# Where the sums of squares are added, how the last groups are cut, and when the norms are taken

**Profile.** How to read it: one execution, slowest core, us unless ns; L and a number is a source line. 1 busy time by engine, 2 the same in 40 slices (tenths; PEclk the granted TensorE clock), 3 DMA queues, 4 the chain that set the end, 5 groups by cost and what they waited for, 6 DMA issues and landing times.

```text
span 1159.4 us, 14285 instructions
## 1 busy us (share of the span) xinstructions
PE 1150.3 (99%) x5166; PEld 965.2 (83%) x5166; DVE 550.3 (47%) x762; ACT 531.7 (46%) x819; POOL 210.5 (18%) x175
## 2 busy tenths in 40 slices
PE   8999999999999999999999999999999999999998
PEld 7788888888888888888988888888888888888888
DVE  6875656655656556555534333333333333333333
ACT  6765555555555555555534333333333333333332
POOL 0100453443232232232403000000000000000000
PEclk9999999999999999999999999999999999999999
DMA  9710022021011011011010110101101010000000
GB/s 358 267 41 1 1 78 78 1 77 37 1 37 38 1 36 36 0 33 37 1 37 14 55 37 1 37 1 36 36 0 36 0 36 27 9 32 0 19 19 14
DMA packets 21102, 46.48 MB, mean 40 GB/s; under 512 B 1856, under 2 KB 3904, under 8 KB 20800
## 3 DMA queue, kind: packets, MB, share of 16 engines
q1 hardware_dynamic: 20480, 45.36, 11.1%
q10 hardware_dynamic: 576, 0.52, 0.1%
HBM read 33.56 MB, written 12.32 MB: 40 GB/s over the span
## 4 chain that ended last, share of the span: by engine, by line
PE 97%; DMA 1%; DVE 1%; ACT 0%; issue 0%; SPq 0%; DVEq 0%
PE bank L700 19%; PE bank L701 19%; PE bank L702 19%; PE y_psum L700 13%; PE y_psum L701 13%; PE y_psum L702 13%; PE bank L707 2%; DMA qk_raw<-k 1%; DMA qk_raw<-q 0%; PE y_psum L821 0%; PE y_psum L822 0%; DVE sq_sum L543 0%; DVE sq_sum L550 0%; ACT qk_sq L387 0%; DVE q_rnorm L595 0%; DVE win_lo L557 0%
## 5 line engine op out<-in xcount | busy, mean ns | idle before, releaser
L702 PE MATMUL y_psum<-hidden_hi,wo_lo 128*128 128x512 f32 (+1 forms) x672 | 258.5, 385 | 0.0
L700 PE MATMUL y_psum<-hidden_hi,wo_hi 128*128 128x512 f32 (+1 forms) x672 | 258.5, 385 | 0.0
L701 PE MATMUL y_psum<-hidden_lo,wo_hi 128*128 128x512 f32 (+1 forms) x672 | 258.4, 385 | 0.0
L624 DVE SCALAR_TENSOR_TENSOR bank<-bank,act_out 128x512 f32<-128x512 f32 (+1 forms) x192 | 131.4, 684 | 201.7 <-ACT act_out L430 201.7
L635 DVE TENSOR_TENSOR hidden<-bank,act_out 128x512 f32<-128x512 f32 (+1 forms) x144 | 97.9, 680 | 267.2 <-PE bank L702 263.1
L430 ACT ACTIVATE act_out<-bank 128x512 f32<-128x512 f32 (+1 forms) x192 | 113.2, 589 | 185.7 <-PE bank L702 181.0
L444 ACT ACTIVATE hidden_hi<-hidden 128x512 fp32r<-128x512 f32 (+1 forms) x144 | 90.0, 625 | 225.4 <-DVE hidden L635 225.4
L308 POOL TENSOR_TENSOR x_lo<-x_raw,x_hi 128x512 fp32r<-128x512 f32 (+1 forms) x48 | 60.4, 1280 | 535.6 <-ACT x_hi L402 528.8
L441 ACT ACTIVATE act_out<-bank 128x512 f32<-128x512 f32 (+1 forms) x144 | 85.0, 590 | 149.5 <-PE bank L702 149.4
L639 DVE TENSOR_TENSOR hidden_lo<-hidden,hidden_hi 128x512 fp32r<-128x512 f32 (+1 forms) x144 | 98.8, 686 | 111.2 <-ACT hidden_hi L444 111.2
L701 PE MATMUL bank<-x_lo,w_hi 128*128 128x512 f32 (+1 forms) x384 | 147.8, 385 | 0.0
(11 more groups left out here) (99 smaller groups left out, 1274.6 us busy)
## 6 DMA issues: line engine op xcount, KB each, us to landing
x_raw<-vT SPq DMA_DIRECT2D x11, 512.0 KB, 5.2
normalised_x<-y SPq DMA_DIRECT2D x11, 512.0 KB, 3.1
x_raw<-normalised_x SPq DMA_DIRECT2D x11, 512.0 KB, 4.2
outT<-y SPq DMA_DIRECT2D x11, 512.0 KB, 3.0
qk_raw<-q SPq DMA_DIRECT2D x9, 512.0 KB, 8.3
qk_raw<-k SPq DMA_DIRECT2D x9, 512.0 KB, 9.7
win_raw<-w_in SPq DMA_DIRECT2D x4, 512.0 KB, 11.0
qk_raw<-w_out SPq DMA_DIRECT2D x2, 1024.0 KB, 13.0
```

What stands on the lines that cost most here:

```text
L624: dve.scalar_tensor_tensor(out=pre, in0=pre, scalar=0.0, in1=act_out[:, f % 2, 0:w], op0=ALU.max, op1=ALU.mult).then_inc(hidden_done, 1)
L700: pe.matmul(out, left[0], right[0], start=start, stop=False)
L701: pe.matmul(out, left[0], right[1], start=False, stop=False)
L702: return pe.matmul(out, left[1], right[0], start=False, stop=stop)
```

**Old kernel.**

| what | value |
|---|---|
| time, median of 3 runs | 1161.64 us (1161.35 to 1162.31) |
| profiled execution, its own time | 1161.39 us |
| span of the profile | 1159.4 us |
| TensorE (PE) busy, matmuls | 1150.3 us, 99% of the span |
| VectorE (DVE) busy | 550.3 us, 47% |
| ScalarE (ACT) busy | 531.7 us, 46% |
| GpSimd (POOL) busy | 210.5 us, 18% |
| TensorE's share of the chain that ended last | 97% |

**Task.**

```python
qn = q / (np.linalg.norm(q, axis=1, keepdims=True) + 1e-06)   # q, k, v: 6016 tokens x 256
kn = k / (np.linalg.norm(k, axis=1, keepdims=True) + 1e-06)   # norms over the tokens
s = kn.transpose(0, 2, 1) @ qn / tau                          # 256 x 256
a = np.exp(s - s.max(-1, keepdims=True))
a /= a.sum(-1, keepdims=True) + 1e-09
x = v @ a
h = np.maximum(x @ w_in, 0.0)                                 # 256 -> 2048
x = h * h @ w_out                                             # 2048 -> 256
xn = x / np.sqrt(np.mean(x * x, -1, keepdims=True) + 1e-06) * rms_g
g = xn @ w_gate                                               # 256 -> 1536
out = (g / (1.0 + np.exp(-g)) * (xn @ w_val)) @ w_out2        # 1536 -> 256
```

**Patch.** The nine last groups of four blocks become seven of four and five of 2, 2, 2, 1 and 1, the five in two of the slots, each with a semaphore of its own. Squares of groups 7, 9 and 11 are added by GpSimd into the sum in SBUF; those of the other groups up to 13 by VectorE into a second sum, in PSUM. VectorE then folds the second sum into the first, halves it, adds three of the last groups, halves again, and adds the last two. Six groups (still 12 blocks) are held, and the norms come after the first two of them in row 0. The transposes of row 0 stand ahead of the last three groups of row 1. TensorE multiplies ones by ones six times at its start. ScalarE takes one square root at its start, and three of the splits of w_in and those of v move to later places on ScalarE and VectorE.

```diff
--- before.py
+++ after.py
@@ -23,12 +23,17 @@
 
 BLOCKS = TOKENS // P
 GROUP = 4
-SIZES = [1, 1, 1, 1, 2, 2, 3] + [GROUP] * 9
+SIZES = [1, 1, 1, 1, 2, 2, 3] + [GROUP] * 7 + [2, 2, 2, 1, 1]
 K_APART = 4
 GROUPS = len(SIZES)
 FIRST = [sum(SIZES[:g]) for g in range(GROUPS)]
 QK_SLOTS = 6
-HELD = 3
+ENDING = 5
+FULL = GROUPS - ENDING
+PLACE = [(g % QK_SLOTS, 0) for g in range(FULL)] + [(2, 0), (2, 2), (3, 0), (3, 2), (3, 3)]
+ON_POOL = (7, 9, 11)
+HELD, HELD_FIRST = 6, 2
+WARM_UP = 6
 
 LAG1, LAG2 = 3, 2
 BANKS = 4
@@ -161,6 +166,8 @@
 
         small_loaded, constants_set = sem("small_loaded"), sem("constants_set")
         qk_loaded = [sem(f"qk_loaded{i}") for i in range(QK_SLOTS)]
+        end_loaded = [sem(f"end_loaded{i}") for i in range(ENDING)]
+        pool_summed, psum_cleared = sem("pool_summed"), sem("psum_cleared")
         win_loaded = [sem(f"win_loaded{i}") for i in range(FF1 // TILE)]
         wo1_loaded = [sem(f"wo1_loaded{i}") for i in range(2)]
         qk_squared, sq_summed, sq_folded, group_scored = sem("qk_squared"), sem("sq_summed"), sem("sq_folded"), sem("group_scored")
@@ -194,6 +201,19 @@
         PIECE_TILES = len(pieces) // PIECES_AT_ONCE
         UNROLLED = (PIECE_TILES + 2) // 2
 
+        def group(g):
+            slot, at = PLACE[g]
+            return slot, slice(at, at + SIZES[g])
+
+        def group_loaded(g):
+            return (qk_loaded[g % QK_SLOTS], 32 * (g // QK_SLOTS + 1)) if g < FULL else (end_loaded[g - FULL], 32)
+
+        sum_psum = y_psum[:, :, :, :].rearrange("p a c n -> p (a c n)").rearrange("p (s b d) -> p s b d", s=2, b=GROUP)
+
+        def sums_before(g):
+
+            return sum(1 for i in range(g) if i not in ON_POOL)
+
         def known(n, below):
 
             return isinstance(n, int) and n < below
@@ -204,14 +224,16 @@
         @block.sync
         def _(sp):
             def load_group(g):
-                n, slot = SIZES[g], g % QK_SLOTS
+                slot, to = group(g)
                 if g >= QK_SLOTS:
-                    sp.wait_ge(group_scored, g - QK_SLOTS + 1)
-                    sp.wait_ge(qk_squared, g - QK_SLOTS + 1)
-                at = slice(FIRST[g], FIRST[g] + n)
-                sp.dma_start(qk_raw[:, slot, 0, 0:n, :], q_blocks[:, at, :]).then_inc(qk_loaded[slot], 16)
+                    user = g if g < FULL else FULL + slot - 2
+                    sp.wait_ge(group_scored, user - QK_SLOTS + 1)
+                    sp.wait_ge(qk_squared, user - QK_SLOTS + 1)
+                at = slice(FIRST[g], FIRST[g] + SIZES[g])
+                loaded, _ = group_loaded(g)
+                sp.dma_start(qk_raw[:, slot, 0, to, :], q_blocks[:, at, :]).then_inc(loaded, 16)
                 if g >= K_APART:
-                    sp.dma_start(qk_raw[:, slot, 1, 0:n, :], k_blocks[:, at, :]).then_inc(qk_loaded[slot], 16)
+                    sp.dma_start(qk_raw[:, slot, 1, to, :], k_blocks[:, at, :]).then_inc(loaded, 16)
 
             def load_x(source, t, n, buf):
 
@@ -244,8 +266,8 @@
                 sp.dma_start(win_raw[:, :, at], w_in.rearrange("(c p) n -> p c n", p=P)[:, :, at]).then_inc(win_loaded[cut], 16)
             load_x(vT_t, 0, 0, 0)
             load_x(vT_t, 1, 1, 1)
-            sp.wait_ge(group_scored, GROUPS - 4)
-            sp.wait_ge(qk_squared, GROUPS - 4)
+            sp.wait_ge(group_scored, FULL - 2)
+            sp.wait_ge(qk_squared, FULL - 2)
             for half in range(2):
                 at = slice(half * F1 * D // 2, (half + 1) * F1 * D // 2)
                 sp.dma_start(wo1_raw[:, at], w_out1[:, at]).then_inc(wo1_loaded[half], 16)
@@ -294,11 +316,16 @@
             pool.memset(eps_col[:, :], RMS_EPS).then_inc(constants_set, 1)
             pool.memset(minus_half_eps[:, :], -0.5 * RMS_EPS).then_inc(constants_set, 1)
             pool.memset(three_halves[:, :], 1.5).then_inc(constants_set, 1)
-            pool.memset(sq_sum[:, :, :, :], 0.0).then_inc(constants_set, 1)
+            pool.memset(sq_sum[:, :, :, :], 0.0).then_inc(pool_summed, 1)
             pool.memset(identity[:, :], 0.0).then_inc(constants_set, 1)
-            pool.wait_ge(constants_set, 6)
+            pool.wait_ge(constants_set, 5)
             pool.affine_select(out=identity[:, :], in_=identity[:, :], compare_op=ALU.not_equal, fill=1.0,
                                base=0, pattern=[[-1, P]], channel_multiplier=1).then_inc(constants_set, 1)
+            for n, g in enumerate(ON_POOL):
+                pool.wait_ge(qk_squared, g + 1)
+                pool.wait_ge(pool_summed, n + 1)
+                pool.tensor_tensor(sq_sum[:, :, :, :], sq_sum[:, :, :, :], qk_sq[:, g % 2, :, :, :],
+                                   ALU.add).then_inc(pool_summed, 1)
 
             def x_low(t, n, buf):
 
@@ -379,18 +406,24 @@
             for g in range(K_APART):
                 at = slice(FIRST[g], FIRST[g] + SIZES[g])
                 act.dma_start(qk_raw[:, g, 1, 0:SIZES[g], :], k_blocks[:, at, :]).then_inc(qk_loaded[g], 16)
+            act.wait_ge(constants_set, 6)
+            act.activation(k_norm[:, 0:1], eps_col[:, :], ACT.Sqrt)
             for g in range(GROUPS):
-                n, slot = SIZES[g], g % QK_SLOTS
-                act.wait_ge(qk_loaded[slot], 32 * (g // QK_SLOTS + 1))
-                if g >= 2:
-                    act.wait_ge(sq_summed, g - 1)
-                act.activation(qk_sq[:, g % 2, :, 0:n, :], qk_raw[:, slot, :, 0:n, :], ACT.Square).then_inc(qk_squared, 1)
-            for cut in range(CUTS):
+                n = SIZES[g]
+                slot, at = group(g)
+                act.wait_ge(*group_loaded(g))
+                if g - 2 in ON_POOL:
+                    act.wait_ge(pool_summed, ON_POOL.index(g - 2) + 2)
+                elif g >= 2:
+                    act.wait_ge(sq_summed, sums_before(g - 1))
+                act.activation(qk_sq[:, g % 2, :, 0:n, :], qk_raw[:, slot, :, at, :], ACT.Square).then_inc(qk_squared, 1)
+
+            def win_high(cut):
                 at = slice(cut * TILE, (cut + 1) * TILE)
                 act.wait_ge(win_loaded[cut], 16)
                 act.activation(win_hi[:, :, at], win_raw[:, :, at], ACT.Copy).then_inc(win_hi_done, 1)
 
-
+            win_high(0)
             act.wait_ge(norms_ready, 1)
             act.activation(k_norm[:, :], k_norm_psum[:, 0:DC], ACT.Sqrt).then_inc(norms_rooted, 1)
             act.activation(q_norm[:, :], q_norm_psum[:, 0:D], ACT.Sqrt).then_inc(norms_rooted, 1)
@@ -401,14 +434,17 @@
                 act.wait_ge(x_loaded[buf], 16 * (i + 1))
                 act.activation(x_hi[:, buf, :, 0:w], x_raw[:, buf, :, 0:w], ACT.Copy).then_inc(x_hi_done, 1)
 
-            x_high(0, 0, 0, 0)
-            x_high(0, 1, 1, 1)
+            win_high(1)
+            win_high(2)
             for c in range(DC):
                 act.wait_ge(max_ready, c + 1)
                 act.activation(expd[:, c, :], score[:, c, :], ACT.Exp, bias=minus_max[:, c:c + 1], scale=k_rnorm[:, c:c + 1],
                                accum_out=row_sum[:, c:c + 1]).then_inc(exp_done, 1)
                 act.wait_ge(attn_turned, c + 1)
                 act.activation(attnT_hi[:, :, c * P:(c + 1) * P], attnT_psum[c], ACT.Copy).then_inc(attnT_hi_done, 1)
+                if c == 0:
+                    win_high(3)
+                    x_high(0, 0, 0, 0)
 
 
             for n in range(W1_PARTS):
@@ -487,7 +523,7 @@
                     step1(t, f, width(t))
                     if not first:
                         norm_part(t - 1, f, 1 - buf)
-                    if f == 7 and not first:
+                    if f == 7:
                         if isinstance(t, int) and t == TILES - 1:
                             x_high(TILES // 2, TILES, 0, 0)
                         else:
@@ -534,22 +570,36 @@
 
         @block.vector
         def _(dve):
-            dve.wait_ge(constants_set, 7)
-            for g in range(GROUPS):
+            dve.memset(sum_psum, 0.0).then_inc(psum_cleared, 1)
+            dve.wait_ge(psum_cleared, 1)
+
+            def add_squares(g, total):
                 n = SIZES[g]
                 dve.wait_ge(qk_squared, g + 1)
-                if g > 0:
-                    dve.wait_ge(sq_summed, g)
-                dve.tensor_tensor(sq_sum[:, :, 0:n, :], sq_sum[:, :, 0:n, :], qk_sq[:, g % 2, :, 0:n, :],
+                if sums_before(g) > 0:
+                    dve.wait_ge(sq_summed, sums_before(g))
+                dve.tensor_tensor(total[:, :, 0:n, :], total[:, :, 0:n, :], qk_sq[:, g % 2, :, 0:n, :],
                                   ALU.add).then_inc(sq_summed, 1)
-            half = GROUP // 2
-            while half:
-                dve.wait_ge(sq_summed, GROUPS)
-                if half < GROUP // 2:
-                    dve.wait_ge(sq_folded, 1)
-                dve.tensor_tensor(sq_sum[:, :, 0:half, :], sq_sum[:, :, 0:half, :], sq_sum[:, :, half:2 * half, :],
-                                  ALU.add).then_inc(sq_folded, 1)
-                half //= 2
+
```

(53 more changed lines are left out.)

**Outcome.** Change in run time: +0.88%.

| kernel | time, median | ratio to before, 95% interval |
|---|---|---|
| before | 1161.64 us | 1 |
| after | 1171.91 us (1171.07 to 1172.43) | 1.0088 (1.0076 to 1.01) |

The account below looks back on a forecast made before the run. Up to 50 us a chain from loads through sums to norms bounds the kernel, then TensorE; sums near 48 plus norms, held instructions and transposes put weight products near 57, before near 49.8: 1168.5 us, range 1164.6 to 1171.5.

Parts of the forecast that it names:

- the chain through the shared square buffer: ScalarE and GpSimd, groups 7 to 13: three rounds of 1.91 + 4.7 us put group 13's square near 34.6.
- GpSimd's addition of 2048 elements: One addition of squares on GpSimd, estimated at 4.7 us by scaling 1.85 us for 768 elements.
- the tail on VectorE: Folds and additions in series after group 13's sum near 38.8: together 9.3 us, so sums end near 48.
- PSUM saves nothing: VectorE's work on the sum in PSUM: no time saved there, the fold from PSUM counted at 2.29 us.
- more than one part to blame: If only GpSimd were fast, VectorE's tail of 9.3 us would still cost about 3.
- the price of the work behind the stall: TensorE after the sums: norms 1.1 us, 28 held instructions 6, transposes and last 8 held 2.1; weight products near 57.
- the length of the stall: TensorE asks for the norms near 39.3 us, sums end near 48: it stands still for almost 9 us.

**Why the prediction was right about the stall and short by 3.4 us.**

The main cause: the norms were moved ahead while the sums they need were moved back. TensorE asked for the sums at 38.2 us and got them at 48.3, where they had been ready at 41.8 before the change; it stood still for 10.2 us, its clock fell to half, and it worked at half clock for 6 us more. With the summing put back to one sum on VectorE and the norms put back behind the first row of scores, everything else as changed, the kernel took 1161.8 us, against 1161.6 before the change and 1171.9 after it.

**Right: the chain through the shared square buffer.** Groups 7, 9, 11 and 13 are squared into the same buffer, so each square waits for GpSimd's addition of the one before. The forecast estimated 4.7 us for GpSimd's addition of 2048 elements, from 1.85 us for 768 (plain proportion would give 4.9), and set the square of group 13 near 34.6; the trace has 4.55 us and 34.26. With GpSimd's three groups given to VectorE the kernel took 1167.9 us, 4.1 less.

**Right: the tail on VectorE.** The forecast counted 9.3 us of folds and additions in series behind the last large group; the trace has 9.7 (38.60 to 48.32). The sums were expected near 48 and came at 48.3. That PSUM saves nothing was right too: 2.30 us there, 2.29 in SBUF.

**Right in kind, short in size: more than one part to blame.** Even with GpSimd out of the way the forecast left a loss of about 3 us from VectorE's tail; with GpSimd's groups given to VectorE 6.2 were measured (1167.85 less 1161.64). TensorE still waited 6.4 us, and there too it came back at half clock (granted 0.50 from 42 to 50 us). From the norms to the weight products it took 12.1 us (44.83 to 56.94) where a TensorE at full clock took 8.8; without these 3.3 us the loss would be an estimated 2.9, so it is again the clock that was left out.

**Wrong: the price of the work behind the stall.** This is the step that failed. The forecast gave the norms 1.1 us, the 28 held instructions 6, and wrote only "perhaps TensorE also restarts slowly", with no time for it in the sum. Norms and held instructions took 10.1 us and not 7.1 (48.46 to 58.56). The granted clock shows why: 0.50 from 41 to 54 us. With TensorE's stall filled with spare matmuls the clock stayed at 1.00, the same work took 7.2 us (49.06 to 56.23), and the kernel took 1168.8 us, 3.1 less, although TensorE did no more useful work than before. That is also nearly the forecast, 1168.5: the sum was right for a TensorE at full clock, with no term off by more than about half a microsecond, and the measured 1171.91 lay 0.4 us above the range.

**Slightly off: the length of the stall.** Expected were almost 9 us, from 39.3; it was 10.2, from 38.2, because TensorE was about 1 us further than the forecast had it. Its 152 score products took 34.50 us (0.227 each), where before the change 164 took 38.03 (0.232 each), and the 12 taken off are 2.7 us at 16 in 3.62, not 2.5. Whether the warm-up or the loads made the faster start was not tried. This moves no end, as the norms start from the sums: an earlier TensorE only waits longer.

**Why asking earlier could not pay here.** VectorE's additions came one group behind the loads, and before the change their folds ended as TensorE finished the first row: neither had slack. With all squares added by VectorE into one sum in SBUF, and the norms asked for early, the sums came at 42.3, TensorE waited 4.4 us and again lost its clock: 1165.8 us. With the same sum and the norms behind the first row again it waited 1.3 us, kept its clock at 1.00, and the kernel was back at 1161.8.

**What to carry to other kernels.**

Before a consumer is moved ahead, look whether its producer has slack; where the producer runs at the pace of the loads, the consumer's move only turns work into waiting. Work given to a slower engine through a buffer that a later group needs makes the whole sequence run at that engine's pace, here 6.6 us a round for two groups that were loaded in 5.1. And price a stall of TensorE with what stands behind it at half clock: here 10.2 us of standing still cost some 3 more.

**What the runs showed of the hardware beyond that.**

A stall of 4.36 us was enough to lose the clock: in the kernel with one sum on VectorE and early norms the granted clock was still 1.00 at 42.1 us and 0.50 from 42.2, so it fell 0.3 us before the work came back at 42.45, and the first 6.5 us of that work, to 48.95, were done at 0.50. A stall of 1.32 us, with the same sum and late norms, did not lose it (granted 1.00 throughout). The clock did not fall at one fixed time after TensorE's last product: 2.5 us after it in the kernel after the change (38.23 to 40.8), 4.1 here (38.10 to 42.2).

GpSimd's additions of squares took 4.54 to 4.55 us each, with a VectorE addition into PSUM beside each of them for 2.0 to 2.3 us; none ran without one, so that this cost them nothing is not shown. A later instruction of GpSimd was stretched. In the kernel with one sum on VectorE and early norms, VectorE and GpSimd at the same moment, both with two operands in SBUF:

```profile
55.40 1.22 DVE L597 TENSOR_TENSOR win_lo<-win_raw,win_hi 128x1024 fp32r<-128x1024 f32 x1
55.43 2.34 POOL L335 TENSOR_TENSOR x_lo<-x_raw,x_hi 128x512 fp32r<-128x512 f32 x1 [51.96 <-ACT x_hi L435]
```

GpSimd's 2.34 us stand against 1.28, the mean of the four such subtractions in the first 70 us before the change, where VectorE had no work with two operands in SBUF beside most of their time; VectorE's 1.22 are what it takes before the change too (mean 1.216). All six kernels with the moved splits show it: this subtraction and the next take 3.58 to 3.61 us together, where two took 2.50 and 2.56 before. It cost no time in the kernel shown, as TensorE waited for nothing after its norms there up to 70 us. The Trainium skill, "GPSIMD Engine Reference", section 1, says that the two share their way to SBUF and that VectorE's instructions with two inputs from SBUF contend; these six runs agree. Whether it would have slowed GpSimd's sums had VectorE added in SBUF beside them was not tried.
